# Attention tile loop: output transposes moved behind the scores, router logits in two 64-token halves

### What does this kernel compute?

```python
scores = scale * np.matmul(q, k.transpose(0, 1, 3, 2)) + bias       # -slope * distance
scores = np.where(keep, scores, -1000000000.0)
a = np.exp(scores - scores.max(-1, keepdims=True))
a = a / (np.sum(a, axis=-1, keepdims=True) + 1e-09)
x = np.matmul(a, v)                                                 # rows: 3072 tokens x 512
logits = x @ w_gate                                                 # 512 x 8
# each token goes to one expert, by order of logits, 384 tokens per expert
out[mask] = np.maximum(x[mask] @ w1[e], 0.0) @ w2[e]                # per expert
h = out @ w_in
return (np.maximum(h, 0.0) + alpha * np.minimum(h, 0.0)) @ w_out
```

### What was edited?

The transposes of the outputs (`transposed(psM, OTs)`) move from behind the logits to right behind the scores, and the scaled rows (`xt`) on VectorE move with them, to behind the fourth `biased`. The transposes of Q wait for those rows (`s_xn`). The logits' four products of 128 tokens become eight of 64 tokens each, which write the two halves of the PSUM partitions, and stand directly in front of the products with V. ScalarE does three exponentials before its first pair copy, not one, and the fourth before it copies Q. SyncE stores the rows before it loads Q and K.

```diff
@@ -220,14 +220,14 @@
                     sp.wait_ge(s_kt, 1)
                     load_k(1)
                     for g in range(TT + 2):
+                        if g >= 2:
+                            sp.wait_ge(s_xn, g - 1)
+                            sp.dma_start(x_rows[g - 2], xt).then_inc(s_xst, 16)
                         if g + 2 < TT:
                             sp.wait_ge(s_qt, g + 2)
                             load_q(g + 2)
                             sp.wait_ge(s_kt, g + 2)
                             load_k(g + 2)
-                        if g >= 2:
-                            sp.wait_ge(s_xn, g - 1)
-                            sp.dma_start(x_rows[g - 2], xt).then_inc(s_xst, 16)
                         if g >= 1 and g < TT:
                             sp.wait_ge(s_pv, 4 * g)
                             if g % NT >= 2:
@@ -316,20 +316,20 @@
                                 act.wait_ge(s_l, g - 2)
                             act.activation(OTs, psO[:, :], ACT.Copy).then_inc(s_otc, 1)
                         if g < TT:
-                            probabilities(g, 0)
+                            for h in range(3):
+                                probabilities(g, h)
                         if 1 <= g <= TT:
                             copy_pair(g - 1, 0)
                         if g < TT:
-                            probabilities(g, 1)
+                            probabilities(g, 3)
                         if g + 1 < TT:
                             queries(g + 1)
                         if g < TT:
-                            probabilities(g, 2)
-                            probabilities(g, 3)
+                            probabilities(g, 4)
                         if 1 <= g <= TT:
                             copy_pair(g - 1, 2)
                         if g < TT:
-                            for h in range(4, H):
+                            for h in range(5, H):
                                 probabilities(g, h)
                 with act.Else():
                     with act.Fori(0, H) as h:
@@ -442,8 +442,15 @@
 
                     for g in range(TT + 2):
                         if 1 <= g < TT:
-                            for h in range(5):
+                            for h in range(4):
                                 biased(g, h)
+                        if g >= 2:
+                            dve.wait_ge(s_ot, g - 1)
+                            if g >= 3:
+                                dve.wait_ge(s_xst, 16 * (g - 2))
+                            dve.tensor_tensor(heads(xt), heads(psM[:, :]), by_head(rinv[:, g % 2, :], D), ALU.mult).then_inc(s_xn, 1)
+                        if 1 <= g < TT:
+                            biased(g, 4)
                         if 1 <= g <= TT:
                             copy_pair(g - 1, 1)
                         if 1 <= g < TT:
@@ -460,10 +467,6 @@
                             dve.tensor_tensor(lgp[:, g % 2], psS[0][:, 0:H * NE].rearrange("p (h e) -> p h e", h=H), by_head(rinv[:, g % 2, :], NE), ALU.mult).then_inc(s_lm, 1)
                             dve.wait_ge(s_lm, g - 1)
                             dve.tensor_reduce(L[:, g - 2, :], lgp[:, g % 2].rearrange("p h e -> p e h"), AX.X, ALU.add)
-                            dve.wait_ge(s_ot, g - 1)
-                            if g >= 3:
-                                dve.wait_ge(s_xst, 16 * (g - 2))
-                            dve.tensor_tensor(heads(xt), heads(psM[:, :]), by_head(rinv[:, g % 2, :], D), ALU.mult).then_inc(s_xn, 1)
                         if 1 <= g <= TT:
                             r = rinv[:, (g - 1) % 2, :]
                             dve.wait_ge(s_exp, 8 * g)
@@ -596,14 +599,20 @@
                     for g in range(TT + 2):
                         if g < TT:
                             scores(g)
+                        if g >= 2:
+                            pe.wait_ge(s_otc, g - 1)
+                            pe.wait_ge(s_ke, min(g + 1, TT))
+                            if g > TT:
+                                pe.wait_ge(s_xn, g - 2)
+                            transposed(psM, OTs).then_inc(s_ot, 1)
                         if 1 <= g <= TT:
                             transpose_pair(g - 1, 0)
                             transpose_pair(g - 1, 1)
                         if g + 1 < TT:
                             pe.wait_ge(s_ldq, 16 * (g + 2))
                             pe.wait_ge(s_ke, g + 1)
-                            if g >= 3:
-                                pe.wait_ge(s_xn, g - 2)
+                            if g >= 2:
+                                pe.wait_ge(s_xn, g - 1)
                             transposed(psM, qn).then_inc(s_qt, 1)
                         if 1 <= g <= TT:
                             transpose_pair(g - 1, 2)
@@ -613,7 +622,6 @@
                             pe.wait_ge(s_qe, g + 2)
                             transposed(psM, kn).then_inc(s_kt, 1)
                         if g >= 2:
-                            pe.wait_ge(s_otc, g - 1)
                             if g < TT:
                                 pe.wait_ge(s_ttr, 8 * g + 4)
                             else:
@@ -621,13 +629,10 @@
                             if g == 2:
                                 pe.wait_ge(s_const, 1)
                             for c in range(DC):
-                                last = pe.matmul(psS[0][:, c * 2 * NE:(c + 1) * 2 * NE], OTs[:, c * P:(c + 1) * P], wgz[:, c, :],
-                                                 start=True, stop=True, skip_group_check=True)
+                                for a in range(2):
+                                    last = pe.matmul(psS[0][a * D:(a + 1) * D, c * 2 * NE:(c + 1) * 2 * NE], OTs[:, c * P + a * D:c * P + (a + 1) * D], wgz[:, c, :],
+                                                     start=True, stop=True, skip_group_check=True)
                             last.then_inc(s_l, 1)
-                            pe.wait_ge(s_ke, min(g + 2, TT))
-                            if g + 1 >= TT:
-                                pe.wait_ge(s_xn, g - 2)
-                            transposed(psM, OTs).then_inc(s_ot, 1)
                         if 1 <= g <= TT:
                             times_v(g - 1)
                     pe.wait_ge(s_lm, TT)
```

### What does the profiler show before the change?

One profiled execution on the slowest core, in us unless ns is written; L12 is line 12 of the kernel. 1 busy time (PEld: TensorE's weight loads), 2 busy tenths in 40 slices (PEclk: granted clock), 3 DMA queues, 4 the chain that ended last, 5 costly groups with the idle time before them and its releaser, 6 DMA issues.

```text
span 1162.3 us, 22884 instructions
## 1 busy us (share of the span) xinstructions
PE 1095.6 (94%) x7861; PEld 979.6 (84%) x7861; DVE 580.3 (50%) x1842; ACT 471.0 (41%) x1137; POOL 439.2 (38%) x422
## 2 busy tenths in 40 slices
PE   5999999339999999999999999999999999999997
PEld 4888888229988988898889888988898899898986
DVE  6877876554452445254434543553445245524452
ACT  4777777013334333433433343324332433343333
POOL 3777200024225423442453245225521562255224
PEclk9999999659999999999999999999999999999999
DMA  5888653023012302220121113011301130123011
GB/s 130 206 221 224 152 140 95 21 82 92 1 39 72 90 0 63 75 60 25 48 81 45 36 45 99 18 36 45 106 11 36 45 113 4 36 63 99 0 46 62
DMA packets 135614, 83.20 MB, mean 72 GB/s; under 512 B 83920, under 2 KB 118736, under 8 KB 135568
## 3 DMA queue, kind: packets, MB, share of 16 engines
q1 hardware_dynamic: 128928, 60.86, 19.2%
q0 software_dynamic: 6640, 21.76, 6.1%
HBM read 70.02 MB, written 12.58 MB: 71 GB/s over the span
## 4 chain that ended last, share of the span: by engine, by line
PE 73%; issue 3%; POOL 2%; DVE 2%; ACT 0%; POOLq 0%; DVEq 0%
PE b_bank L1252 24%; PE b_bank L1254 22%; PE b_bank L1253 22%; PE b_bank L1232 3%; POOL w_lo L868 1%; POOL out_dram L908 1%; PE b_bank L1247 1%; PE b_bank L1221 1%; PE b_bank L1234 0%; PE b_bank L1208 0%; ACT x_gathered L967 0%; DVE onehot L1028 0%; DVE onehot L1052 0%; POOL w_lo L872 0%; POOL x_gathered L878 0%
## 5 line engine op out<-in xcount | busy, mean ns | idle before, releaser
L900 POOL TENSOR_TENSOR hT_lo<-g,hT_hi 128x384 fp32r<-128x384 f32 x128 | 129.6, 1012 | 376.3 <-ACT hT_hi L955 376.2
L1252 PE MATMUL b_bank<-yT_hi,wi_hi 128*128 128x384 f32 x512 | 176.0, 344 | 0.0
L1254 PE MATMUL b_bank<-yT_hi,wi_lo 128*128 128x384 f32 x512 | 172.4, 337 | 0.0
L1253 PE MATMUL b_bank<-yT_lo,wi_hi 128*128 128x384 f32 x512 | 171.6, 335 | 0.0
L1189 DVE SCALAR_TENSOR_TENSOR g<-neg,minus_slope,g 128x384 f32<-128x384 f32 x128 | 86.5, 675 | 146.0 <-ACT neg L952 145.0
L1252 PE MATMUL b_bank<-wo_hi,hT_hi 128*128 128x512 f32 x384 | 154.5, 402 | 0.0
L1253 PE MATMUL b_bank<-wo_lo,hT_hi 128*128 128x512 f32 x384 | 151.3, 394 | 0.0
L1254 PE MATMUL b_bank<-wo_hi,hT_lo 128*128 128x512 f32 x384 | 151.2, 394 | 0.0
L955 ACT ACTIVATE hT_hi<-g 128x384 fp32r<-128x384 f32 x128 | 67.2, 525 | 179.1 <-DVE g L1189 179.1
L951 ACT ACTIVATE g<-b_bank 128x384 f32<-128x384 f32 x128 | 62.8, 491 | 150.4 <-PE b_bank L1254 143.3
L868 POOL TENSOR_TENSOR w_lo<-w_stage,w_hi 128x512 fp32r<-128x512 f32 x66 | 88.6, 1342 | 88.3 <-ACT w_hi L916 88.1
(11 more groups left out here) (176 smaller groups left out, 2030.8 us busy)
## 6 DMA issues: line engine op xcount, KB each, us to landing
w_stage<-in_moe_w_dram SPq DMA_DIRECT2D x134, 256.0 KB, 2.8
arena<-in_q_dram SPq DMA_DIRECT2D x24, 256.0 KB, 3.2
arena<-in_k_dram SPq DMA_DIRECT2D x24, 256.0 KB, 3.8
arena<-in_v_dram SPq DMA_DIRECT2D x24, 256.0 KB, 4.2
x_rows<-arena SPq DMA_DIRECT2D x24, 256.0 KB, 2.8
stage<-in_moe_w_in_dram POOLq DMA_DIRECT2D x16, 256.0 KB, 4.6
stage<-in_moe_w_out_dram POOLq DMA_DIRECT2D x16, 256.0 KB, 3.8
arena<-in_v_dram SPq DMA_DIRECT2D x16, 32.0 KB, 2.6
```

The source lines that it names most:

```text
L900: pool.tensor_tensor(hT[1][:, s % 3, :], g32[:, s % 2, :], hT[0][:, s % 3, :].bitcast(F32), ALU.subtract).then_inc(t_gr, 1)
L1252: pe.matmul(dst, stat[0], mov[0], start=first, stop=False)
L1253: pe.matmul(dst, stat[0], mov[1], start=False, stop=False)
L1254: return pe.matmul(dst, stat[1], mov[0], start=False, stop=last_)
```

### How fast was the old version?

| what | value |
|---|---|
| median of three runs | 1163.47 us |
| the profiled execution: time, span | 1164.22 us, 1162.3 us |
| TensorE busy over the span (matmuls) | 1095.6 us, 94% |
| ScalarE, VectorE busy over the span | 471.0 us, 580.3 us |
| attention at 140 to 155 us: TensorE, VectorE, ScalarE busy | 15.00, 11.11, 11.71 of 15.00 us |
| attention at 170 to 185 us: TensorE, VectorE, ScalarE busy | 15.00, 11.52, 12.00 of 15.00 us |
| granted TensorE clock at 60 to 200 us | 1.00 of full speed |
| TensorE busy at 200 to 215 us, at 215 to 230 us | 7.30, 5.50 of 15.00 us |

### Did it help?

About level: a run takes 0.29% less time than it did.

The changed kernel takes 1160.18 us (median of 11 runs, 1158.88 to 1161.80) against 1163.64 us (median of 11, 1162.88 to 1164.02): a ratio of 0.9971, 95% interval 0.9962 to 0.9981. The forecast was 1168 us, slower.

A forecast was written before the change was run, and what follows sets the result against it. The prediction took TensorE as the attention stage's bound: shorter logits against some 0.5 us of new idling per tile gave tiles of 8.3 or 8.7 us, about +2 or +11 us over 24 tiles; forecast 1168 us, between 1161 and 1177.

The forecast's parts named there:

- TensorE is the bound, busy back to back: Attention stage: TensorE works without gaps, one full tile taking 8.23 us, so the change's sum is made there, against new waits.
- The price of the logits: Logits on TensorE, today 0.96 us: as 16 instructions on 64 columns they take about 0.5 us or 0.95 us.
- The two cases: Logits of 0.5 us if loads of the halves overlap, held a little more likely, or 0.95 us, saving nothing.
- the wait through ScalarE's queue: Before K's transposes: ScalarE's queue delays them to 5.3 us after the scores, today 4.34; TensorE idles some 0.5 us.
- the case of short logits: Logits of 0.5 us per tile: a tile of 8.3 us, about +2 us over 24 tiles.
- From K's transposes to the next scores: Rest of the tile on TensorE: 3.89 - 0.46 - 0.96 = 2.47 us plus the logits.
- The last tile: End of the stage: the last logits come about 1 us later, behind transposes and scaled rows, on the way to the routing.

### Why was the prediction wrong?

**The main cause of the measured outcome.** The kernel became 3.5 us faster because the logits fell from 0.95 to 0.48 us per tile and, at the same time, the outputs' transposes no longer stood behind them in wait for K's copy out of the shared PSUM bank. Neither part does it alone: with only the halves, in the old order, the kernel took 1162.82 us (ratio 0.9994, 0.9985 to 1.0004) and a full tile 8.24 us, because the outputs' transposes still started 1.41 us after K's; with only the new order it took 1165.58 us. Together a full tile takes 7.89 us against 8.23. In the old order with the halves, TensorE's wait ends with VectorE's copy of K; that there was such a slack was shown by computing the halves twice in the old place, which cost 0.19 us per tile where the second 16 instructions take about 0.5.

**"TensorE is the bound, busy back to back": true of the rows and too simple.** Behind K's transposes two chains ended together in the kernel before, in the tile that begins at 137.24 us: the logits, behind which the outputs' transposes start at 142.98, and VectorE's copy of K, which ends at 142.93. TensorE's rows show no idle time there and so do not show the second chain; only the copy's own row does. For the full change this did no harm to the sum, since the outputs' transposes were moved; for the halves alone it would have promised a gain that does not come.

**The price of the logits: right, but held too loosely.** The prediction gave 0.5 us if neighbours on different halves overlap, and 0.95 if they went at the pace of the products with V; 0.48 was measured. The two cases were given nearly even chances, and the middle between them pushed the forecast up by several us. The pace of V's products was a poor guide: they move 128 columns each, the logits 16. With the halves not alternating the logits took 0.75 us, a step of 0.047 us against 0.030 when they alternate and 0.120 on 128 columns. The Trainium skill, page "TensorE: Matmul & The Clock Gate", section "LDWEIGHTS (loading the stationary operand)", gives a load the time of its columns divided by 1.2, in ns; the estimate by it would be 107 ns for 128 columns and 53 for 64. The measured 0.120 and 0.047 us lie near that. The 0.030 us of alternating halves is well below it, which suggests that loads for different halves run beside each other; no run shows the loads themselves doing so.

**The failed step: the wait through ScalarE's queue.** The prediction let K's transposes wait until ScalarE had worked through four exponentials, a pair copy and the copy of Q, summed this to 5.3 us after the scores, and so took TensorE to idle 0.5 us per tile. Measured were 4.97 us, and 0.14 us of waiting more than before. The sum was too long: from the first exponential ScalarE's starts are 0.51, 0.49, 0.50, 0.47 and 0.50 us apart, then 0.72 to K's transposes, 3.19 us in all against some 3.5 assumed. The pair copy counts 0.47 us and not its 0.60, since the next exponential starts before it has ended, and the 0.1 us added for read-outs does not appear. And the queue was not the limit that it was taken for: with ScalarE's order of before put back, two exponentials fewer ahead of the copy of Q, the kernel took 1159.73 us, the same, and K's transposes started after 4.94 us. What ties with it is the one PSUM bank that goes from outputs to Q to K: transposes of the outputs at 1.93 us, their scaled rows at 2.70, Q's transposes at 3.53, Q's copy at 4.25, K's transposes at 4.97. With only the store of the rows put back behind the loads, a step in which the scaling came 0.80 us later, with the first exponential on time, had K's transposes 0.77 us later. VectorE's own queue adds next to nothing to this round: with four `biased` ahead of it the scaling starts 0.77 us after the outputs' transposes, and with none, in the last but one step of the loop, 0.75 us (197.45 - 196.70). A kernel with a second bank was not tried. The 0.33 us by which the wait was overstated is 5.0 us over the 15 full tiles, most of the 5.5 us between the case of short logits as forecast (+2 us) and what came (-3.5 us).

**From K's transposes to the next scores: right.** Forecast 2.47 us plus 0.5 for the logits, measured 2.92. Two small errors hide in it and cancel: the outputs' transposes had cost 0.59 us in their old place (181.94 to 182.53), not 0.46, and the narrower logits start 0.1 us later behind K's transposes than the wide ones did.

**The last tile: wrong in sign.** The last tile's logits were to reach the routing 1 us later. They came 0.28 us later (their last reduction starts 15.74 us after the last scores, where it started after 15.46), and the stage's end took 0.32 us less. In the program the routing starts only when the last rows are stored, and their scaling moved ahead: the last scaling starts 14.88 us after the last scores (203.48 - 188.60), where it started after 15.65 (208.31 - 192.66), while the logits lie beside that path. That the store is what the routing waits for is read from the program and was not tried.

**Not foreseen: the store.** SyncE now stores the rows ahead of its loads, and the prediction gave this no weight. With it undone alone the kernel took 1172.90 us, since the rows' single buffer is not free when VectorE comes back to it: VectorE waits for the store's DMA in nine steps, 9.7 us in all, and TensorE for VectorE's scaling 12.8 us, against 2.0 in the changed kernel.

**Not foreseen: less slack for VectorE's pair copies.** The saving of 0.35 us per full tile is partly given back in the first 100 us, by 1.3 us of extra waits, 0.73 of them in the step shown here. In the timeline after (GpSimd, VectorE, TensorE):

```profile
78.35 1.27 POOL L271 TENSOR_TENSOR wo_lo<-stage,wo_hi 128x512 fp32r<-128x512 f32 x1
78.53 1.14 DVE L462 COPY arena<-arena 128x64 f32<-128x64 f32 x1
79.59 0.68 DVE L411 COPY arena<-a_bank 128x512 f32<-128x512 f32 x1
...
80.32 0.66 PE L589 MATMUL a_bank<-arena 128*64 128x128 f32 x8 [0.51 <-DVE arena L411]
```

VectorE's copy of the global keys, 64 elements, takes 1.14 us where its median is 0.19, and ends as GpSimd's operation ends; the last pair copy comes late and V's products wait 0.51 us. The kernel before has one such copy too, of 1.19 us, at 31.70 us; the step that holds it, of 8.24 us, shows nothing of it. The Trainium skill, page "SBUF — State Buffer", section "Who interferes with whom", says that a VectorE copy in a two-port mode and a GpSimd instruction lock each other out of a shared pair of ports for a whole instruction; the trace agrees, with the two ends at 79.62 and 79.67, but which mode the copy ran in it does not show. That this is why the changed kernel's runs spread over 2.9 us, where those of before spread over 1.1, was not tried.

### What carries over to other kernels?

Where an engine is busy without a gap, look for a second chain that ends at the same moment: shared buffers between two engines above all. A saving in the work beside such a chain is worth nothing until what waits for the buffer is moved elsewhere, so try the parts of a change alone before judging any. Price a queue by the distances of its starts, not by the sum of its durations, and ask what else ends at the same moment before calling it the limit. When a producer moves earlier in a loop, move the transfer that empties its buffer with it.

### What did the runs show of the hardware?

- Short float32 products on alternating column halves of TensorE follow each other every 0.030 us; the same products with neighbours on one half every 0.047 us; on all 128 columns, with half as many instructions, every 0.120 us. This stage ran at the granted clock 1.00, the level of 2.4 GHz.
- A product on one half can start while logits of the other half are still going: with the halves not alternating, V's first product starts at 151.36, between logits that start until 151.53.
- A copy of 64 float32 elements per partition inside SBUF took 0.18 to 1.19 us, the long one of them shown beside a GpSimd operation of 1.27 us.
- Four float32 transposes into a PSUM bank and VectorE's copy of its 512 elements out of it: the next transposes into the bank started 1.41 us after the first ones, whether TensorE had work in between or waited.
- ScalarE's 128x512 copy out of PSUM lasted 0.58 us, and the next exponential started 0.47 us after it.
